# The opening of a fused attention and expert kernel: the first head's operands written by engines in place of transfers, one activation table in the norm, and filler products on TensorE

### What is the reference?

```python
c_n = centroids / (np.linalg.norm(centroids, axis=-1, keepdims=True) + 1e-06)
q_assign = np.argmax(np.einsum('bhsd,hcd->bhsc', q_n, c_n), axis=-1)
k_assign = np.argmax(np.einsum('bhsd,hcd->bhsc', k_n, c_n), axis=-1)
mask = q_assign[:, :, :, None] == k_assign[:, :, None, :]
scores = scale * np.matmul(q, k.transpose(0, 1, 3, 2))
scores = np.where(mask, scores, -1000000000.0)
...
attn = attn / (np.sum(attn, axis=-1, keepdims=True) + 1e-09)
return np.matmul(attn, v).astype(np.float32)
```

### Which lines change?

It has five parts. **The norm**: DVE squares and sums; ACT takes the root as the exponential of half the logarithm, in the table that the rest of the kernel uses, loaded at the start. **First head's operands**: ACT copies the first head's four high parts to their rows itself (`first_operands_hi`), DVE subtracts for the two low parts, and `rows_copy(0, 0)` leaves SP's queue. `KH`, `QH`, `KL` and `QL` are still made, for head 1. **Rank and masks of pair 0**: the product with `desc` moves from POOL to DVE; the mask rows of `K2` move from ACT to DVE, those of `Q2` stay on ACT. **Filler products** (`keep_clock`): products of 384 columns on a tile of ones into a PSUM bank that nothing else uses at that time, 11 ahead of everything on PE, 9 behind the first logits, 4 behind the one-hot transposes. **Waits**: `load_raw(1)` also waits for DVE's first maximum, and ACT's `mask_to_rows(0, 0)` for all of `rows_in[0]`.

```diff
                 at_least(sp, q_lo, m)
+                if isinstance(m, int) and m == 1:
+                    sp.wait_ge(arg_step, 1)
...
-            rows_copy(0, 0)
...
+            def keep_clock(n):
+                pe.wait_ge(warm_ready, 1)
+                for _ in range(n):
+                    pe.matmul(ps[:, 5, 0:HS], PTh[:, 0, 0, 0:P], PTh[:, 0, 0, :], start=True, stop=True)
+            keep_clock(11)
...
             logits(0, 0)
             logits(0, 1)
+            keep_clock(9)
             onehot_transposes(0, 0)
             onehot_transposes(0, 1)
+            keep_clock(4)
             scores(0, 0, 0, 0)
             scores(0, 0, 1, 0)
             steps(emit, first_hidden)(pe)
...
-            act.wait_ge(cent_in, 16)
-            act.activation(csq, cent_sb, ACT.Square, accum_out=small[:, 0:1]).then_inc(cn_sq, 1)
-            act.wait_ge(cn_sq, 1)
-            act.activation(small[:, 1:2], small[:, 0:1], ACT.Sqrt).then_inc(cn_sq, 1)
             act.preload_act_table_set("natural_log_exp_and_others")
+            act.wait_ge(cn_sq, 2)
+            act.activation(small[:, 1:2], small[:, 0:1], ACT.Ln).then_inc(cn_sq, 1)
+            act.wait_ge(cn_sq, 3)
+            act.activation(small[:, 1:2], small[:, 1:2], ACT.Exp, scale=0.5).then_inc(cn_sq, 1)
...
-            def first_mask_rows(half):
+            def first_operands_hi():
+                act.wait_ge(k_in, 16)
+                act.activation(K2[0:D, 0, :].bitcast(F32R), Kraw[0:D, :], ACT.Copy).then_inc(first_hi, 1)
+                act.wait_ge(q_in, 16)
+                act.activation(Q1[0:D, 0, :].bitcast(F32R), Qraw[0:D, :], ACT.Copy, scale=SCALE).then_inc(first_hi, 1)
+                act.activation(K1[D:P, 0, :].bitcast(F32R), Kraw[0:D, :], ACT.Copy).then_inc(rows_in[0], 16)
+                act.activation(Q1[D:P, 0, :].bitcast(F32R), Qraw[0:D, :], ACT.Copy, scale=SCALE).then_inc(rows_in[0], 16)
+            def first_mask_q(half):
                 act.wait_ge(onehot_T, half + 1)
-                for dst, row in ((Q2, 0), (K2, D)):
-                    act.activation(dst[D:D + NC, 0, half * HS:(half + 1) * HS].bitcast(F32R),
-                                   ps[row:row + NC, 7 - half, 0:HS], ACT.Identity, scale=mscale[row:row + NC, 0:1],
-                                   bias=mscale[row:row + NC, 1:2]).then_inc(rows_in[0], 8)
+                act.activation(Q2[D:D + NC, 0, half * HS:(half + 1) * HS].bitcast(F32R), ps[0:NC, 7 - half, 0:HS],
+                               ACT.Identity, scale=mscale[0:NC, 0:1], bias=mscale[0:NC, 1:2]).then_inc(rows_in[0], 16)
...
+            first_operands_hi()
             keys_hi(0)
             queries_hi(0)
             act.wait_ge(mscale_ready, 4)
-            first_mask_rows(0)
-            first_mask_rows(1)
+            first_mask_q(0)
+            first_mask_q(1)
+            act.wait_ge(rows_in[0], ROWS)
             mask_to_rows(0, 0)
...
+            dve.memset(PTh[:, 0, 0, :].bitcast(F32), 1.0).then_inc(warm_ready, 1)
             dve.memset(cB[:], 0.0).then_inc(cn_ready, 1)
...
-            dve.wait_ge(cn_sq, 2)
+            dve.wait_ge(cent_in, 16)
+            dve.tensor_tensor(csq, cent_sb, cent_sb, ALU.mult).then_inc(cn_sq, 1)
+            dve.wait_ge(cn_sq, 1)
+            dve.tensor_reduce(small[:, 0:1], csq, AX.X, ALU.add).then_inc(cn_sq, 1)
+            dve.wait_ge(cn_sq, 4)
...
-            for p in range(2):
-                assign(0, p)
+            dve.wait_ge(first_hi, 1)
+            dve.tensor_tensor(K1[0:D, 0, :].bitcast(F32R), Kraw[0:D, :], K2[0:D, 0, :], ALU.subtract).then_inc(rows_in[0], 16)
+            dve.wait_ge(first_hi, 2)
+            dve.scalar_tensor_tensor(out=Q2[0:D, 0, :].bitcast(F32R), in0=Qraw[0:D, :], scalar=SCALE, in1=Q1[0:D, 0, :],
+                                     op0=ALU.mult, op1=ALU.subtract).then_inc(rows_in[0], 16)
+            assign(0, 0)
+            dve.wait_ge(desc_in, 16)
+            dve.wait_ge(arg_step, 2)
+            rows = OH[:].rearrange("p t (g x) -> p t g x", g=4)[:, :, :, 0:NC]
+            dve.tensor_tensor(rows, rows, desc[:].unsqueeze(1).unsqueeze(1).to_broadcast([P, QT, 4, NC]),
+                              ALU.mult).then_inc(arg_ranked, 1)
+            assign(0, 1)
+            dve.wait_ge(mscale_ready, 4)
+            for half in range(2):
+                dve.wait_ge(onehot_T, half + 1)
+                dve.tensor_scalar(K2[D:D + NC, 0, half * HS:(half + 1) * HS].bitcast(F32R), ps[D:D + NC, 7 - half, 0:HS],
+                                  mscale[D:D + NC, 0:1], mscale[D:D + NC, 1:2],
+                                  ALU.mult, ALU.add).then_inc(rows_in[0], 16)
             maximum(0, 0, 0)
...
-                if isinstance(m, int) and m == 0:
-                    pool.wait_ge(desc_in, 16)
...
+            pool.wait_ge(desc_in, 16)
             keys_lo(0)
             queries_lo(0)
-            rank(0)
```

More of the change, by code:

```diff
@@ L178, in build @@
         cn_ready = sem("cn_ready")
+        warm_ready = sem("warm_ready")
+        first_hi = sem("first_hi")
         waits_carried, waits_carried_sp = sem("waits_carried"), sem("waits_carried_sp")
```

### What did one profiled run look like?

How to read it: one execution, slowest core, us unless ns; L and a number is a source line. 1 busy time by engine, 2 the same in 40 slices (tenths; PEclk the granted TensorE clock), 3 DMA queues, 4 the chain that set the end, 5 groups by cost and what they waited for, 6 DMA issues and landing times.

```text
span 1560.8 us, 25030 instructions
## 1 busy us (share of the span) xinstructions
PE 1527.7 (98%) x8273; PEld 1416.4 (91%) x8273; DVE 1044.2 (67%) x1820; ACT 579.1 (37%) x1220; POOL 562.4 (36%) x404
## 2 busy tenths in 40 slices
PE   6999999999999999999999999999999999999999
PEld 6889888999999998999989889989898989999997
DVE  3888887999888755456555655565655556565655
ACT  4888888887777620111111111111111111111111
POOL 3464554001000312985252343432443434425320
PEclk9999999999999999999999999999999999999999
DMA  4677665200000100111110100101101101011002
GB/s 123 170 177 187 162 172 141 98 1 1 1 1 14 41 28 14 41 38 32 41 41 28 41 23 31 54 13 40 40 27 40 40 27 40 13 40 54 13 13 81
DMA packets 75174, 85.22 MB, mean 55 GB/s; under 512 B 6864, under 2 KB 53104, under 8 KB 75120
## 3 DMA queue, kind: packets, MB, share of 16 engines
q1 hardware_dynamic: 75120, 84.51, 19.4%
HBM read 54.65 MB, written 3.19 MB: 37 GB/s over the span
## 4 chain that ended last, share of the span: by engine, by line
PE 89%; DVE 4%; issue 3%; ACT 3%; ACTq 0%; POOL 0%; DMA 0%; DVEq 0%; POOLq 0%
PE ps L769 11%; PE ps L771 11%; PE ps L770 11%; PE ps L664 9%; PE ps L663 9%; PE ps L662 9%; PE ps L590 3%; PE ps L699 3%; PE ps L700 3%; PE ps L701 3%; PE ps L617 3%; PE ps L574 3%; PE ps L619 2%; PE ps L618 2%; PE ps L531 2%
## 5 line engine op out<-in xcount | busy, mean ns | idle before, releaser
L1327 DVE SCALAR_TENSOR_TENSOR acc<-ps,gate,acc 128x512 f32<-128x512 f32 x372 | 279.0, 750 | 186.4 <-PE ps L771 186.4
L769 PE MATMUL ps<-w2h,hh 128*128 128x512 f32 x768 | 299.1, 389 | 1.5 <-DVE acc L1324 1.5
L770 PE MATMUL ps<-w2l,hh 128*128 128x512 f32 x768 | 299.1, 389 | 0.0
L771 PE MATMUL ps<-w2h,hl 128*128 128x512 f32 x768 | 299.0, 389 | 0.0
L985 ACT ACTIVATE hh<-ps 128x384 fp32r<-128x384 f32 x256 | 119.7, 491 | 371.2 <-PE ps L664 210.5
L1290 DVE SCALAR_TENSOR_TENSOR hl<-ps,hh 128x384 fp32r<-128x384 f32 x256 | 141.6, 554 | 98.0 <-ACT hh L985 91.8
L1023 ACT ACTIVATE p1s<-ps 128x384 f32<-128x384 f32 x56 | 27.6, 492 | 452.8 <-PE ps L664 452.8
L771 PEld LDWEIGHTS ps<-w2h,hl 128*128 128x128 f32 x768 | 144.2, 188 | 30.1
L769 PEld LDWEIGHTS ps<-w2h,hh 128*128 128x128 f32 x768 | 144.2, 188 | 29.9 <-DVE acc L1324 1.9
L770 PEld LDWEIGHTS ps<-w2l,hh 128*128 128x128 f32 x768 | 144.2, 188 | 28.2
L1510 POOL TENSOR_SCALAR w1h<-raw 128x1792 fp32r<-128x1792 f32 x28 | 47.9, 1710 | 286.7 <-PE ps L664 286.4
(11 more groups left out here) (162 smaller groups left out, 3359.8 us busy)
## 6 DMA issues: line engine op xcount, KB each, us to landing
raw<-in_w SPq DMA_DIRECT2D x64, 256.0 KB, 3.2
raw<-in_w SPq DMA_DIRECT2D x32, 512.0 KB, 3.5
K<-KH SPq DMA_DIRECT2D x32, 192.0 KB, 3.8
Q<-QH SPq DMA_DIRECT2D x32, 192.0 KB, 4.0
win_raw<-in_w_in SPq DMA_DIRECT2D x16, 256.0 KB, 4.2
Kraw<-in_kT SPq DMA_DIRECT2D x8, 384.0 KB, 3.1
Qraw<-in_qT SPq DMA_DIRECT2D x8, 384.0 KB, 3.9
vraw<-in_v SPq DMA_DIRECT2D x8, 384.0 KB, 3.5
```

The costliest lines, as they stand in the source:

```text
L769: pe.matmul(o, lh, w2h[b][:, fh, :], start=(fh == 0), stop=False)
L770: pe.matmul(o, lh, w2l[b][:, fh, :], start=False, stop=False)
L771: last = pe.matmul(o, ll, w2h[b][:, fh, :], start=False, stop=(fh == 1))
L1327: dve.scalar_tensor_tensor(out=acc[:, tt, :], in0=y, scalar=g, in1=acc[:, tt, :], op0=ALU.mult, op1=ALU.add).then_inc(y_added, 1)
```

### How fast was the old version?

| | us |
|---|---|
| median of 3 runs | 1563.67 (1563.59 to 1568.05) |
| the profiled execution | 1562.96 |
| its span | 1560.8 |
| PE busy | 1527.7 (98% of the span) |
| DVE, ACT, POOL busy | 1044.2, 579.1, 562.4 |

### What was expected?

TensorE, busy nearly all the span, bounds the kernel, at half clock until 37 us. Low front 2.45 plus first steps 3.7, or high front 5.5 plus 0.9, was taken as 6.3 us: 1556.7, range 1552.3 to 1561.3.

### What happened to the run time?

Change in run time: -0.35%.

| | before | changed kernel |
|---|---|---|
| median, 8 runs each | 1564.76 (1563.39 to 1568.05) | 1559.54 (1557.88 to 1561.56) |
| ratio | | 0.9965, 95% interval 0.9954 to 0.9976 |
| profiled execution, its span | 1562.96, 1560.8 | 1560.49, 1558.7 |

The change makes the kernel 5.2 us faster, 0.35%. So the trace has to say both where the time came from and where half of it went.

What follows compares the result with a forecast made beforehand.

Steps and rivals of the forecast that it cites:

- the sum: Whole kernel: front plus first steps, 6.2 or 6.4 us by which is high, taken as 6.3 off the profiled 1562.96.
- The norm: Front, centroids' landing to end of root: 1.90 us becomes 1.1, saving 0.8, between 0.5 and 1.0.
- The small products: Front, 24 products taking 5.31 us: saved 0 or 2.8 us, by the level of TensorE's clock.
- The choice of the cluster: Front, rank product moved to DVE: 1.3 us saved unblocked, 1.4 lost if blocked twice by POOL; taken as 0.3 saved.
- Masks and the four fillers: Ahead of first scores: mask copies two per engine side by side save 1.35 us; four fillers, 1.3 us, hidden behind them.
- The level: Front and first steps: fillers make TensorE's clock high in one of the two stretches, chance 0.50.
- the forecast's second way: Front high, then a fall in the waits, most first steps low: 5.5 and about 0.9 of the 4.5, 6.4 us.
- the first (high in both stretches): Front and first steps both at the high clock level: 5.5 + 4.5 = 10.0 us saved, 1553.0; chance 0.22.
- The second (fillers do nothing): Front and first steps: fillers do not raise the clock, 2.45 or 1.2 us remain, 1560.5 to 1561.8; chance 0.22.
- The third (a later rise than before): First steps: clock rises later than before, near 50 us in its example, so the kernel is slower, 1568.1; chance 0.04.
- The load of pair 1: Keys behind the third tile's scores, landing at 18 to 19.3: costs nothing, or 0.9 us in the fastest case.
- The transfers of mask rows: On SP behind pair 1's load: two transfers needed by PE in step 4, over 10 us after issue; no cost.

Runs made afterwards that it cites:

- norm_only: The kernel before with only the norm's edit (one table set, square and sum on DVE); 1564.21 us, ratio 0.9990 to before.
- pool_waits_first: The changed kernel, where POOL starts the first pair's subtractions only when DVE's choice of the clusters is done; 1560.36 us, ratio 0.9962 to before.
- top_in_psum: The changed kernel with the second cluster maximum in PSUM, so DVE's last comparison reads one operand there; 1554.24 us, ratio 0.9931 to before.
- gate_spread: The changed kernel with the last 24 gate products two by two between the first expert's wide products; 1558.62 us, ratio 0.9956 to before.
- hold_step0: pool_waits_all with 12 more filler products in step 0, where PE waited for pair 1's keys; 1559.76 us, ratio 0.9968 to before.
- fillers_only: The kernel before with the 24 filler products and nothing else; 1563.79 us, ratio 0.9984 to before.
- pool_waits_all: pool_waits_first, with POOL also holding the keys' subtraction in every later pair until DVE's last comparison is done; 1563.00 us, ratio 0.9985 to before.
- hold_gate: The changed kernel with POOL's wait in the first pair alone, 12 fillers in step 0 and spread gate products; 1558.84 us, ratio 0.9959 to before.
- hold_gate_psum: hold_gate with the second cluster maximum in PSUM; 1556.43 us, ratio 0.9943 to before.

### Why was the prediction right, and where it was not?

The forecast was 1556.7, within 1552.3 to 1561.3; measured were 1559.54. The move is 5.2 us on the medians where the sum said 6.3, and 2.5 between the two profiled executions, for which the sum was made. That the medians came so near the sum is partly luck: the sum was taken off an execution of before that lies 1.8 us under its median of eight runs, and of the 6.4 us that it gave for a high front 4.2 were there at the first exponential and 2.1 at the end of the span. The move is 0.35%, just beyond the 0.3% that counted as no change, though 1559.54 is above the 1559.0 that the prediction had set as the edge of faster.

**The norm**: 0.8 was right (0.83 in norm_only); here the fillers held the transpose until 5.20, which cost 0.27 of it, where the bound said 0.2.

**The small products**: 2.8 at the high level; 2.46 won (5.31 to 2.85).

**The choice of the cluster**: 0.3 saved was expected, 0.34 was lost (8.93 to 13.60, 4.67, against 12.12 to 16.45, 4.33). The mechanism was right, its place was not: the rank product took the hit, and the last comparison began 0.23 ahead of POOL's next subtraction and kept its 0.56.

```profile
10.18 2.18 DVE L1251 TENSOR_TENSOR OH<-OH,desc 128x384 f32<-128x384 f32 x1
...
12.98 0.56 DVE L1107 TENSOR_TENSOR OH<-OH,top 128x384 f32<-128x384 f32 x1
```

```profile
10.13 1.82 POOL L1416 TENSOR_TENSOR KL<-Kraw,KH 128x768 fp32r<-128x768 f32 x1 [8.66 <-ACT KH L829]
...
13.21 2.00 POOL L1416 TENSOR_TENSOR QL<-QLw,QH 128x768 fp32r<-128x768 f32 x1 [0.15 <-POOL QLw L1426]
```

The rule of the Trainium skill, "SBUF — State Buffer", section "Who interferes with whom", which the prediction told, was borne out from both sides: the rank product took 0.56 without POOL beside it in pool_waits_first, and the comparison took 553 to 554 ns beside POOL in top_in_psum, with one of its two operands outside SBUF.

**Masks and the four fillers**: 1.35 was expected. From the first transpose to the first scores it was 3.79 and is now 2.81, 0.98 won: the four fillers ended at 16.41, about 0.4 behind the masks. They were priced as hidden; at the low level, they are not quite.

**The level**: the forecast's second way, "front high, then a fall in the waits", is what the trace shows, except that the fall came right behind the small products already, at 9.1, and the first steps got nothing of the 0.9. Other kernels with the same first 8 us had the same rise; pool_waits_first, gate_spread and hold_step0 had a second one at 12.0, 12.3 and 12.7. Whether a rise comes differs from execution to execution: the profiles of fillers_only, pool_waits_all, hold_gate and hold_gate_psum missed the first one, with the same 11 fillers.

**The step that failed** is the sentence that a microsecond won before 37 us "should therefore come through to the end". 4.20 us were won at the first exponential, and the span ended 2.1 earlier. What the runs show in its place: DVE's last comparison can fall into POOL's subtraction in any pair, at 0.5 us a pair or so, and four pairs in a row did here. With the comparison freed of POOL by the PSUM edit, and nothing else touched, the changed kernel took 5.3 us less and the kernel before 4.4. How a shift at the front sets where the two meet is argued, not shown. The prediction had read that collision in the earlier trace rows, and priced it in the first pair only, though the earlier trace rows show a maximum of 1911 ns among eight pairs, and the opening's took 1.36. That was where the larger gain lay.

**The rivals**: the first (high in both stretches) did not come in the profiled execution, but hold_step0 shows its front. The second (fillers do nothing) is what fillers_only's profile shows for one execution. The third (a later rise than before) was not seen: in the changed kernel the rise at the end of the first steps came at 33.0, 4.4 earlier than the 37.36 of before. The load of pair 1, named as the next limit, became it as soon as the front was 2 us faster. The transfers of mask rows were named, as needed more than 10 us after their issue in the first pair, and priced at nothing; the later pairs' were not looked at.

### What carries over to other kernels?

A collision between two engines that shows once in the opening can come again in every turn of the loop behind it: look at the spread of that instruction's duration over the whole run, since a minimum of 0.56 and a maximum of 1.91 us is the price list. Where the second operand of a small DVE instruction can lie in PSUM, that frees it from POOL. Here it cost nothing (553 ns against 558 at best) and gave 4.4 us in the kernel before, nearly as much as the whole change. And a shift at the start of a loop whose engines are nearly balanced is not carried through to the end as it is: compare the two traces at three or four marks, not only at the start and the end.

### What had not been expected of the hardware

The level of TensorE's clock fell after work without a gap. Near 565 us stood 24 products of 16 columns, 2.7 us long, and TensorE was busy for all of every stretch; the granted clock was 0.50 in the one behind them. That was so in five of 11 profiles with this row of products, so the row alone does not decide it. In the front it fell after 24 small products of 32 columns. Where the narrow ones were spread among wide ones, three profiles show no fall, too few to call the spreading its cause.

The rise was not the same from execution to execution. The same 11 fillers, 3.5 us at 0.32 each, brought one in the profiles of the changed kernel, pool_waits_first, hold_step0, gate_spread and top_in_psum, and none in those of fillers_only, pool_waits_all, hold_gate and hold_gate_psum. In fillers_only this explains a part of the spread of the runs, by their mean granted clocks. It can't explain the 4.7 us of the kernel before, which has no fillers; that spread stays open.
